# Reordering VectorE and ScalarE work in the first two steps of the second MLP

## The diff under test

In VectorE's first step the subtraction for x operand 5 goes ahead of the first addition and that for operand 6 right behind it; the last addition of the step goes ahead of the third product with relu. In its second step the fourth product with relu goes ahead of the third low part. In ScalarE's first step the fourth relu goes ahead of the third high part, and the first two copies of the second step are made at the end of the first, ahead of two pieces of weight preparation. All other steps are as before.

```diff
# ScalarE
-                copied(s, 0, 0, 1.0)
-                copied(s, 0, 3, 1.0)
+                if s != 1:
+                    copied(s, 0, 0, 1.0)
+                    copied(s, 0, 3, 1.0)
...
+                if s == 0:
+                    relu(s, 3)
                 g_high(s, 2)
...
-                relu(s, 3)
+                if s == 0:
+                    copied(s + 1, 0, 0, 1.0)
+                    copied(s + 1, 0, 3, 1.0)
+                else:
+                    relu(s, 3)
                 part_hi(s + 2, 0)
                 part_hi(s + 2, 1)
# VectorE
-                if s >= 1:
+                if s == 0:
+                    x_lower2(c, 5)
+                elif s == 1:
+                    times_relu(s - 1, 3)
+                    g_low(s - 1, 2)
+                else:
                     g_low(s - 1, 2)
                     times_relu(s - 1, 3)
...
                 added(s, 1, 0, 1, 0)
                 if s >= 1:
                     g_low(s - 1, 3)
-                if ends or s == 0:
+                else:
+                    x_lower2(c, 6)
+                if ends:
                     x_lower2(c, 5)
                 added(s, 2, 3, 4, 0)
                 times_relu(s, 0)
-                if ends or s == 0:
+                if ends:
                     x_lower2(c, 6)
...
                 added(s, 5, 2, 4, 5)
+                if s == 0:
+                    added(s, 6, 3, 4, 6)
+                    times_relu(s, 2)
+                    continue
                 if next_x:
                     x_lower2(c + 1, 2)
                 times_relu(s, 2)
```

## The program it belongs to

```python
def reference(**kw):                                  # B, H, S, D = 4, 8, 576, 64
    a = causal softmax attention of q, k, v, mixed by a gate with a memory read (q_n, M_prev, z_prev)
    x = a.transpose(0, 2, 1, 3).reshape(2304, 512)
    x = (sigmoid(x @ w_gate) * (x @ w_val)) @ w_out   # first MLP, 512 -> 1536 -> 512
    h = x @ moe2_w_in                                 # second MLP, 512 -> 2048
    g = h * clip(h + 3.0, 0.0, 6.0) / 6.0
    return g @ moe2_w_out                             # 2048 -> 512
```

## Baseline

| | before |
|---|---|
| measured time, median (range) | 1064.79 us (1064.54 to 1065.19) |
| profiled execution, its time / its span | 1064.1 us / 1062.3 us |
| TensorE matmul busy | 1038.1 us (98%) |
| TensorE weight load busy | 976.5 us (92%) |
| VectorE busy | 712.9 us (67%) |
| ScalarE busy | 658.5 us (62%) |
| GpSimd busy | 536.4 us (50%) |
| granted TensorE clock, mean | 0.997 |
| chain that ended last | TensorE 90%, VectorE 4%, ScalarE 3% |

### Profiler output for the unedited kernel

How to read it: one execution, slowest core, us unless ns; L and a number is a source line. 1 busy time by engine, 2 the same in 40 slices (tenths; PEclk the granted TensorE clock), 3 DMA queues, 4 the chain that set the end, 5 groups by cost and what they waited for, 6 DMA issues and landing times.

```text
span 1062.3 us, 20622 instructions
## 1 busy us (share of the span) xinstructions
PE 1038.1 (98%) x6676; PEld 976.5 (92%) x6676; DVE 712.9 (67%) x1542; ACT 658.5 (62%) x1478; POOL 536.4 (50%) x584
## 2 busy tenths in 40 slices
PE   5999999999999999999999999999999999999998
PEld 4678999999999999999999999988889988898997
DVE  6997777877877877877745444765676655665553
ACT  5888777788777778777764433465556334543333
POOL 6997567568667568667447645158870101000000
PEclk8999999999999999999999999999999999999999
DMA  8553443443543443542314354255555444454411
GB/s 195 140 139 79 116 108 98 117 111 84 133 111 97 118 110 82 135 111 80 87 51 110 91 168 148 92 170 166 169 188 176 123 110 120 120 178 119 120 50 60
DMA packets 126350, 126.92 MB, mean 119 GB/s; under 512 B 12080, under 2 KB 92464, under 8 KB 126000
## 3 DMA queue, kind: packets, MB, share of 16 engines
q1 hardware_dynamic: 125968, 122.07, 41.7%
q10 hardware_dynamic: 288, 3.67, 0.9%
HBM read 106.30 MB, written 19.40 MB: 118 GB/s over the span
## 4 chain that ended last, share of the span: by engine, by line
PE 90%; DVE 4%; ACT 3%; issue 2%; DMA 0%; SPq 0%; DVEq 0%; ACTq 0%
PE ps L831 86%; PE ps L875 3%; DVE prob L1613 1%; PE ps L888 1%; ACT WG L1217 0%; DMA qk_st<-qk_t 0%; ACT h_gate L1378 0%; DVE q_s L1515 0%; DVE Cb L1810 0%; DVE rsum_e L1563 0%; DVE znorm L1579 0%; ACT pt_hi L1189 0%; ACT x_hi L1259 0%; ACT L1234 0%; ACT L1378 0%
## 5 line engine op out<-in xcount | busy, mean ns | idle before, releaser
L831 PE MATMUL ps<-x_hi,WG 128*128 128x288 f32 x1536 | 321.9, 296 | 0.0
L831 PEld LDWEIGHTS ps<-x_hi,WG 128*128 128x128 f32 x1536 | 250.7, 188 | 1.0 <-issue 0.2
L831 PE MATMUL ps<-x_lo,WG 128*128 128x288 f32 x768 | 226.3, 295 | 0.0
L831 PE MATMUL ps<-XC,WC 128*128 128x384 f32 x1008 | 202.5, 336 | 2.1 <-DVE Cb L1810 1.7
L831 PEld LDWEIGHTS ps<-XC,WC 128*128 128x128 f32 x1008 | 180.3, 188 | 17.6 <-issue 3.2
L673 POOL TENSOR_TENSOR WG<-stage,WG 128x512 fp32r<-128x512 f32 x96 | 124.6, 1316 | 92.8 <-ACT WG L1217 92.6
L831 PE MATMUL ps<-wo,G_hi 128*128 128x512 f32 x540 | 168.0, 392 | 0.0
L831 PE MATMUL ps<-h_hi,WO 128*128 128x288 f32 x768 | 164.9, 298 | 0.3 <-DVE Y L1783 0.2
L831 PEld LDWEIGHTS ps<-x_lo,WG 128*128 128x128 f32 x768 | 144.3, 188 | 0.5
L1810 DVE TENSOR_TENSOR Cb<-ps,Cb 128x384 f32<-128x384 f32 x168 | 89.2, 555 | 82.5 <-PE ps L831 80.6
L831 PEld LDWEIGHTS ps<-h_hi,WO 128*128 128x128 f32 x768 | 126.4, 188 | 1.5 <-DVE Y L1783 1.0
(11 more groups left out here) (143 smaller groups left out, 2049.9 us busy)
## 6 DMA issues: line engine op xcount, KB each, us to landing
WC<-w_in_parts SPq DMA_DIRECT2D x112, 256.0 KB, 2.7
stage<-w_out SPq DMA_DIRECT2D x64, 256.0 KB, 2.9
qk_st<-qk_t SPq DMA_DIRECT2D x54, 288.0 KB, 4.4
stage<-w_gate SPq DMA_DIRECT2D x48, 256.0 KB, 3.5
stage<-w_val SPq DMA_DIRECT2D x48, 256.0 KB, 3.0
w_in_parts<-WC SPq DMA_DIRECT2D x42, 256.0 KB, 2.0
qn_st<-q_n SPq DMA_DIRECT2D x16, 256.0 KB, 3.4
w_in_parts<-WC ACTq DMA_DIRECT2D x2, 1792.0 KB, 6.8
```

What stands on the lines that cost most here:

```text
L831: return pe.matmul(o, l, r, start=start, stop=stop, skip_group_check=True)
```

## A guess before measuring

TensorE was taken to bound the kernel where the change acts. The waiting product was to start at 689.63 instead of 691.61, a gain of 1.98 us: 1064.79 - 1.98 = 1062.8 us, range 1062.0 to 1063.9.

## On the chip

The kernel needs nearly the same time, 0.17% less.

| | before | after |
|---|---|---|
| measured time, median (range), 19 executions each | 1065.16 us (1064.28 to 1066.5) | 1063.26 us (1062.4 to 1064.46) |
| ratio to before, 95% interval | | 0.9983 (0.9976 to 0.9989) |
| profiled span | 1062.3 us | 1061.3 us |
| TensorE matmul busy | 1038.1 us | 1039.4 us |
| idle before the products of x and w_in parts | 2.1 us | 0.3 us |

A forecast was written before the change was run, and what follows sets the result against it.

The forecast's parts named there:

- The sum: First step's last VectorE addition: ten instructions at 0.47 us from 684.22, TensorE 0.15 us behind its end, gain 1.98 us.
- The first gap: TensorE idle 0.36 us before 686.22 in the second MLP's start, behind operand 6's subtraction; claimed to go.
- the second gap: TensorE idle 1.68 us before 691.61: second step's second product waits for the bank the first step's last addition empties.
- The other moves: Remaining moves cost nothing on the path: step two's early copies done by 691.5, product needing their banks near 692.1.
- The way to the other side: Subtraction of 0.95 us before the first addition starts late, delaying first step's chain: 1065.7 us; slower by over 0.2%: 0.05.
- The rest of the second gap: Part of TensorE's wait before the second step's second product that stays after the change, some 0.4 us.

## Review

### Why the prediction held, and what it left out

The prediction was 1062.8 us (1062.0 to 1063.9), a gain of 1.98 us just inside the bound of 0.2%; measured were 1063.26 us, a gain of 1.90 us and 0.17%. The path by which it got there held as well. That the first moved subtraction found room on VectorE was in part luck, by 0.05 us.

**The main cause.** One event sets when TensorE gets past the start of the second MLP: the first step's last addition on VectorE, which reads a PSUM bank so that the second step's second product may use it. The change brings this addition forward. Counted from the second MLP's first product, the waiting product starts at 10.17 us instead of 12.18, and the last matmul of the kernel starts 1.98 us earlier. In the traces of all eight kernels that were run the product started 0.14 or 0.15 us behind the end of this addition, which lay anywhere between 10.02 and 12.04 us. The parts add up: with the two x subtractions moved alone the last matmul started 0.82 us earlier (1064.31 us beside 1065.29 us); with everything but the subtractions, 1.14 us (1064.22 us beside 1065.08 us); the sum is 1.96 us, beside 1.98 for the whole. The medians of these two runs, known to about 1 us either way, would not show this.

**The sum.** The prediction counted ten VectorE instructions at 0.47 us from the point that ScalarE's copies set, so that the addition would start 9.49 us after the second MLP's first product, and put TensorE's start 0.15 us behind its end. In the trace after, the addition is the second of two at 689.46, about 9.5 us after that product; the two end at 690.47 and TensorE starts at 690.62, 0.15 us later. Both terms held: the product was predicted at 689.63 - 679.43 = 10.20 us and started at 10.17. The Trainium skill says under "PSUM — Partial Sum Buffer", "Engine vs sequencer instructions", that the queues of ScalarE, VectorE and GpSimd are strict FIFO. The trace before agrees: the addition could not pass the product with relu ahead of it, though that one stood idle 0.59 us for ScalarE.

**The first gap.** The prediction said that the 0.36 us ahead of the first step's seventh product would go, and it went. It is not a term of its own, and the sum rightly held none for it. With the subtractions alone moved it vanished too, the second gap shrank by only 0.26 us (1.68 to 1.42), and the second product still came when the addition let it, 0.87 us earlier. Closing a gap ahead of a later wait only makes that wait longer, unless what ends the wait comes earlier as well. The 0.87 us is the row time of the subtraction on VectorE (685.16 to 686.03 before).

**The other moves.** "The other moves cost nothing on the path" was right as to cost and silent as to worth. ScalarE's early relu and copies, with VectorE's swap in the second step, decide whether the gain is kept: with VectorE's first step alone changed, the second product started just as early (10.17 us), but ahead of the third TensorE stood idle 0.35 us for the copies and the last matmul came only 1.39 us earlier. The last addition alone moved kept 0.53 us of 1.15 (1065.11 us beside 1065.29 us); with ScalarE's moves and the swap added, 1.14. ScalarE's moves and the swap alone gave nothing (1065.34 us beside 1065.08 us). The prediction had the two numbers from which this follows, copies done by 691.5 and a product that wants them near 692.1. Both held: in the trace after they are 12.03 and 12.71 us from the first product, which is 691.46 and 692.14 on the scale of the trace before. But it did not ask what they would be without the moves. The order of copies and weight parts makes 0.15 us of the 0.59 us that these moves are worth; the larger part goes by the traces with the fourth relu, 0.42 us of ScalarE's row, which was not tried apart from VectorE's swap.

**The way to the other side.** A subtraction ahead of the first addition was to hold up ScalarE's chain by up to 0.95 us. It did not: it ran in the time in which VectorE had waited for TensorE (0.83 us idle before), the first addition started 2.30 us after the second MLP's first product in both traces (681.73 and 682.75), and the chain resumed at 4.79 us before and 4.80 us after. It was close, and the prediction did not work it out: the addition started 0.92 us behind the start of the subtraction (681.83 to 682.75), which takes 0.87 us of the row, so only 0.05 us were to spare.

**The rest of the second gap** was put at some 0.4 us; the page shows 0.27 us of idle time. By starts it is larger: 690.62 follows the first output unit (688.79) by 1.83 us, where the unhindered groups at 694.20 and 695.59 are 1.39 us apart, so 0.44 us. The page's idle time before these products fell by about 1.8 us, the product came 2.01 us earlier. The records overlap, as the matmuls that start at 693.16 are shown to end at 694.37 while the next group starts at 694.20, so idle time between them comes out smaller than the delay between starts. The Trainium skill says under "Perfetto Trace Analysis", "Identifying the Most-Contended Engine", that the share of matmul busy time is not a good measure of how close a kernel is to its limit, because pipelined instructions look smaller in the trace. That they look smaller no run here shows, but busy time does mislead here too: the faster kernel has the same 6676 matmuls and 1.3 us more of it (1039.4 us against 1038.1).

**The level.** Of the 0.46 us between the predicted and the measured time, 0.37 us is the kernel before, which took 1064.79 us in the three executions given and 1065.16 us in nineteen.

### What to carry to other kernels

Where one engine is saturated but for a few waits, follow each to the instruction that frees its buffer and ask what stands ahead of that instruction on its in-order engine; count the row from the last point that something else sets, and add it up; here the waiting product came within 0.03 us of that count. Then move the stalled engine's whole row forward and check the next wait against its new time: here a gain of 1.15 us fell to 0.53 us because ScalarE still put a relu and two weight parts ahead of two copies. Where the parts of the kernel that were not touched vary by more than the effect, count from an event just ahead of the change.

### What the runs showed of the hardware that was not expected

- Stalls on TensorE cost a little more than their gap. After a stall the next product followed in 2.51 us (691.61 to 694.12 before) to 2.54 us (690.62 to 693.16 after), in the even flow in 2.43 us (693.16 to 695.59 after), so a restart cost 0.08 to 0.11 us. This is why the third product only 0.07 us late, with the early copies put behind the weight parts, made the fourth 0.15 us late (15.29 instead of 15.14 us).
- The start of the second MLP moved by 2.2 us between profiled executions (679.43 to 681.64) while the length of the second MLP from its first to its last matmul repeated to 0.01 us in the one pair of traces where no wait of TensorE changed (378.85 us before, 378.86 us with ScalarE's moves and the swap alone). A distance between two traces that stood at the fourth product was still there at the last matmul to within 0.05 us.
